# Clustered attention and two feed-forwards: the second feed-forward's seven-product scheme in another form and order

### What is the reference?

```python
def _moe2_ref(x, w_in, w_out):
    h = x @ w_in
    g = h - np.tanh(h)
    return (g @ w_out).astype(np.float32)

def reference(**kwargs):
    attn_out = _attn_ref(**attn_kwargs)            # 2 x 8 heads, 768 tokens, head size 64
    x = attn_out.transpose(0, 2, 1, 3).reshape(1536, 512)
    x = _moe_ref(x=x, **moe_kwargs)                # h = x @ w_in; g = P(h) / Q(h); g @ w_out
    return _moe2_ref(x=x, **moe2_kwargs)           # w_in 512 x 2048, w_out 2048 x 512
```

### What was edited?

The seven products get another form, with shared sums: products 1 and 2 have plain blocks, 6 and 2 and 7 and 3 accumulate in a bank that holds an earlier product, and `p1` is kept once. Their order becomes 1, 6, 2, 7, then six output chunks (18 matmuls), then 5, 4, 3, then six more. x and the weights have four sums each in place of five. The sums and low parts of x and the low part of the output weights go from GpSimd to VectorE; the weights' sums stay on GpSimd, as four operations of 256 columns. On VectorE both weight low parts of the next quad stand behind the fourth subtraction of a quad.

```diff
-        PRODUCTS = [1, 4, 2, 7, 5, 3, 6]
+        PRODUCTS = [1, 6, 2, 7, 5, 4, 3]
+        W_AT = {1: 0, 2: D2, 4: UP, 5: UP + D2, 7: 2 * UP, 6: 2 * UP + D2, 3: 3 * UP}
...
-        DVE_X_AT = {23: (0, 4), 39: (0, 1), 40: (0, 7)}
-        POOL_X_AT = {37: (0, 5), 38: (0, 2), 41: (0, 3), 43: (0, 6)}
-        POOL_WS_AT, ACT_WS_AT = {39: 0, 42: 1}, {42: 0, 44: 1}
-        DVE_WS_AT = {42: (0, 0), 43: (0, 1)}
-        X1_SUMS_IN = {1: (1, 4), 2: (7, 3), 3: (6,)}
-        X1_LOWS_IN = {3: (1,), 4: (4, 7), 5: (3, 5), 6: (6,), 7: (2,)}
+        DVE_X_AT = {23: (0, 1), 24: (0, 2), 38: (0, 5), 39: (0, 7), 40: (0, 3), 41: (0, 6), 42: (0, 4)}
+        DVE_XS_AT = {36: (0, 6), 37: (0, 4)}
+        DVE_WL_AT = {43: (0, 0), 44: (0, 1)}
+        X1_SUMS_IN = {1: (5, 7), 2: (6, 4)}
+        X1_LOWS_IN = {3: (5, 7), 4: (6, 4), 5: (3, 1), 6: (2,)}
...
         @block.gpsimd
             for q in range(QUADS):
-                g2_low(q, 0)
-                g2_low(q, 1)
-                if q > 0:
-                    out_low(q)
-                g2_low(q, 2)
-                if q + 2 < QUADS:
-                    weight_sums(q + 2)
-                g2_low(q, 3)
-                for name in X1_SUMS_IN.get(q, ()):
-                    x_sum(name)
+                if 2 <= q + 1 < QUADS:
+                    for part in range(4):
+                        weight_sum(q + 1, part)
+                for gi in range(4):
+                    g2_low(q, gi)
...
         @block.scalar
                 if q > 0:
-                    keep(q, 0)
-                keep(q, 1)
+                    keep_p1(q)
+                    if more:
+                        weight_highs(q + 1, 0)
+                    keep_c11(q)
...
                 tanh(q, 3)
                 g2_high(q, 2)
+                out_high(q)
                 g2_high(q, 3)
...
         @block.vector
+            def u2(q):
+                dve.wait_ge(m_done, 7 * q + 2)
+                dve.wait_ge(m_copied, 2 * q + 1)
+                dve.tensor_tensor(u2_sb[:, :], p1_sb[:, :], BANKS[1 - q % 2], ALU.add).then_inc(c_done, 1)
+            def u3(q):
+                dve.wait_ge(m_done, 7 * q + 4)
+                dve.tensor_tensor(u3_sb[:, :], p1_sb[:, :], BANKS[1 - q % 2], ALU.add).then_inc(c_done, 1)
+            def c22(q):
+                dve.wait_ge(m_done, 7 * q + 5)
+                dve.tensor_tensor(h_sb[1][:, :], u3_sb[:, :], BANKS[q % 2], ALU.add).then_inc(c_done, 1)
...
             for q in range(QUADS):
+                if q > 0:
+                    out_low(q - 1)
+                    u2(q)
+                    for name in X1_SUMS_IN.get(q, ())[:1]:
+                        x_sum(1, name)
+                    for name in X1_LOWS_IN.get(q, ())[:1]:
+                        x_low_part(1, name)
+                    u3(q)
+                    c22(q)
+                    sub(q, 0)
+                c21(q)
+                c12(q)
...
+                for gi in range(1, 4):
+                    sub(q, gi)
+                if 2 <= q + 1 < QUADS:
+                    weight_lows(q + 1, 0)
+                    weight_lows(q + 1, 1)
+                for name in X1_SUMS_IN.get(q, ())[1:]:
+                    x_sum(1, name)
+                for name in X1_LOWS_IN.get(q, ())[1:]:
+                    x_low_part(1, name)
...
         @block.tensor
                 if i == 0:
-                    pe.wait_ge(wi_lo_done, 2 * q + 2)
+                    pe.wait_ge(wi_lo_done, 3 * q + 1)
...
                 elif i == 1:
+                    pe.wait_ge(wi_lo_done, 3 * q + 3)
...
-                bank = m_x if name in (1, 2, 5) else m_y
+                bank = BANKS[q % 2 if name in (1, 2, 5, 3) else 1 - q % 2]
...
-            CHUNKS = [[], [(0, cl) for cl in range(3)], [], [(1, cl) for cl in range(3)], [(2, cl) for cl in range(3)],
-                      [(3, cl) for cl in range(3)], []]
             for q in range(QUADS + 1):
-                for i in range(len(PRODUCTS)):
+                for part, products in enumerate((range(4), range(4, 7))):
                     if q < QUADS:
-                        product(q, i)
+                        for i in products:
+                            product(q, i)
...
                     else:
-                        for gi, cl in CHUNKS[i]:
-                            chunk(q - 1, gi, cl)
+                        for gi in GI_ORDER[2 * part:2 * part + 2]:
+                            for cl in range(3):
+                                chunk(q - 1, gi, cl)
```

More of the change, by code:

```diff
@@ L175, in clustered_attention_then_two_ffns @@
         with ExitStack() as second:
-            xc1_hi = sb(second, "xc1_hi", [P, 5, 2 * TH], F32R)
+            xc1_hi = sb(second, "xc1_hi", [P, 4, 2 * TH], F32R)
         f_a = [sb(ctx, f"f_a{i}", [P, BLK]) for i in range(2)]
@@ L190, in clustered_attention_then_two_ffns @@
                 wo_lo.append(sb(second, f"wo_lo{i}", [P, 2, DM], F32R))
-            m_sb = [sb(second, f"m_sb{i}", [P, TH]) for i in range(3)]
-            v_sb = sb(second, "v_sb", [P, TH])
-            u_sb = sb(second, "u_sb", [P, TH])
+            p1_sb = sb(second, "p1_sb", [P, TH])
+            u2_sb = sb(second, "u2_sb", [P, TH])
+            u3_sb = sb(second, "u3_sb", [P, TH])
             h_sb = [sb(second, f"h_sb{i}", [P, TH]) for i in range(4)]
@@ L200, in clustered_attention_then_two_ffns @@
             with ExitStack() as landing:
-                xc1_sum = sb(landing, "xc1_sum", [P, 5, 2 * TH])
-            xc1_lo = sb(second, "xc1_lo", [P, 5, 2 * TH], F32R)
+                xc1_sum = sb(landing, "xc1_sum", [P, 4, 2 * TH])
+            xc1_lo = sb(second, "xc1_lo", [P, 4, 2 * TH], F32R)
             out_more = sb(second, "out_more", [P, 2, DM])
@@ L205, in clustered_attention_then_two_ffns @@
             weight_chunk(c)
[L206 to L209, removed]
+        xb_lo = sb(ctx, "xb_lo", [P, 2, 2 * TH], F32R)
         out_sb = [f_bc[:, i, :] for i in range(4)] + [out_more[:, i, :] for i in range(2)]
@@ L411, in clustered_attention_then_two_ffns @@
         TOKENS = [[0, 1, 2, 4, 5, 6], [3, 7, 11, 8, 9, 10]]
-        PRODUCTS = [1, 4, 2, 7, 5, 3, 6]
+        PRODUCTS = [1, 6, 2, 7, 5, 4, 3]
+        W_AT = {1: 0, 2: D2, 4: UP, 5: UP + D2, 7: 2 * UP, 6: 2 * UP + D2, 3: 3 * UP}
         X_SUMS = [{}, {}]
         X_HI, X_LO = [{}, {}], [{}, {}]
-        for p, order, his, sums, lows in (
-                (0, (1, 7, 3, 6), xc0_hi, None, None), (1, (1, 4, 7, 3, 6), xc1_hi, xc1_sum, xc1_lo)):
-            for i, name in enumerate(order):
+        for p, his in ((0, xc0_hi), (1, xc1_hi)):
+            for name, dh, th in ((1, 0, 0), (2, 1, 0), (3, 1, 1)):
+                X_HI[p][name], X_LO[p][name], X_SUMS[p][name] = (x_half(x, p, dh, th) for x in (x_hi, x_lo, x_raw))
+            for i, name in enumerate((5, 7, 6, 4)):
@@ L418, in clustered_attention_then_two_ffns @@
                 X_HI[p][name] = x_slot(his[:, i, :], p)
                 if p == 1:
[L420 to L425, removed]
+                    X_SUMS[p][name] = x_slot(xc1_sum[:, i, :], p)
@@ L426, in clustered_attention_then_two_ffns @@
+                    X_LO[p][name] = x_slot(xc1_lo[:, i, :], p)
+        for i, name in enumerate((1, 2)):
+            X_LO[0][name] = x_slot(xb_lo[:, i, :], 0)
+        for name, of, dh, th in ((5, 0, 0, 1), (7, 1, 0, 1), (6, 1, 0, 0), (4, 1, 1, 0)):
             X_SUMS[0][name] = x_half((xh_raw, x_raw)[of], 0, dh, th)
             X_LO[0][name] = x_half((x_hi, x_lo)[of], 0, dh, th)
-        X_HI[0][4], X_SUMS[0][4], X_LO[0][4] = (x_slot(t[:, :], 0) for t in (xc4_hi, xc4_sum, xc4_lo))
-        X_HIGHS = [(0, 4), (0, 2), (0, 5), (0, 1), (0, 7), (0, 3), (0, 6),
-                   (1, 2), (1, 5), (1, 1), (1, 4), (1, 7), (1, 3), (1, 6)]
@@ new lines, in clustered_attention_then_two_ffns @@
+        X_LOWS = X_HIGHS
+        X_SUM_ORDER = [(0, 5), (0, 7), (0, 6), (0, 4), (1, 5), (1, 7), (1, 6), (1, 4)]
+        ACT_X_AT = {21: (0, 1), 22: (0, 2), 36: (0, 5), 37: (0, 7), 38: (0, 3), 39: (0, 6), 40: (0, 4)}
+        DVE_X_AT = {23: (0, 1), 24: (0, 2), 38: (0, 5), 39: (0, 7), 40: (0, 3), 41: (0, 6), 42: (0, 4)}
+        DVE_XS_AT = {36: (0, 6), 37: (0, 4)}
+        POOL_WS_AT = {39: ((0, 0), (0, 1)), 40: ((0, 2), (0, 3)), 41: ((1, 0),), 42: ((1, 1),), 43: ((1, 2),), 44: ((1, 3),)}
+        ACT_WH_AT = {41: (0, 0), 42: (0, 1), 45: (1, 0)}
@@ L454, in wait_chunk @@
+        GI_ORDER = (0, 2, 1, 3)
+        TILE_OF = (0, 1, 1, 0)
+        HALF_OF = (0, 1, 0, 1)
         def wait_chunk(engine, q, gi):
             p, i = divmod(q, PER)
-            if i == PER - 1 and gi in (1, 3):
-                engine.wait_ge(y2_last, 6 * p + (3 if gi == 1 else 6))
-            else:
[L460 to L464, removed]
@@ L465, in clustered_attention_then_two_ffns @@
-        m_x, m_y = h_ps[0][:, 0:TH], h_ps[1][:, 0:TH]
+            if i == PER - 1 and gi >= 2:
+                engine.wait_ge(y2_last, 6 * p + (3 if gi == 2 else 6))
+            else:
```

(185 more changed lines are left out.)

135 lines of the change are left out of this document (36 added, 99 removed).

### Where does the old version spend its time?

One profiled execution on the slowest core, in us unless ns is written; L12 is line 12 of the kernel. 1 busy time (PEld: TensorE's weight loads), 2 busy tenths in 40 slices (PEclk: granted clock), 3 DMA queues, 4 the chain that ended last, 5 costly groups with the idle time before them and its releaser, 6 DMA issues.

```text
span 793.4 us, 12003 instructions
## 1 busy us (share of the span) xinstructions
PE 769.0 (97%) x4114; PEld 675.7 (85%) x4114; DVE 616.0 (78%) x935; ACT 552.9 (70%) x1076; POOL 388.3 (49%) x398
## 2 busy tenths in 40 slices
PE   7999999999999999999999999899899998999997
PEld 7899999999988788888888888678788887888885
DVE  5898898898887999998877999975666656555452
ACT  5788898898898788787665886655555445454442
POOL 3345565565583621222222255446866666456633
PEclk9999999999999999999999999999999999999999
DMA  7486686665532430000000011001111223213002
GB/s 174 97 197 160 150 193 151 159 160 122 135 79 78 148 107 26 1 1 0 1 1 0 1 54 53 28 27 53 54 54 53 86 74 105 82 54 106 29 27 79
DMA packets 68557, 62.70 MB, mean 79 GB/s; under 512 B 30705, under 2 KB 54801, under 8 KB 68497
## 3 DMA queue, kind: packets, MB, share of 16 engines
q1 hardware_dynamic: 68352, 61.91, 29.2%
q10 hardware_dynamic: 144, 0.03, 0.0%
HBM read 37.78 MB, written 3.19 MB: 52 GB/s over the span
## 4 chain that ended last, share of the span: by engine, by line
PE 71%; DVE 14%; ACT 6%; POOL 5%; issue 3%; DMA 0%; SPq 0%; DVEq 0%; POOLq 0%; ACTq 0%
PE h_ps L1656 11%; PE y_ps L1621 11%; PE h_ps L1603 11%; PE y_ps L1677 8%; PE s_ps L1523 7%; PE pt_ps L1534 7%; PE pv_ps L1557 7%; PE h_ps L1677 5%; DVE f_a L1338 2%; POOL wo_lo L791 1%; DVE f_bc L1340 1%; DVE f_t L1342 1%; POOL g_lo L796 1%; DVE f_bc L1315 1%; DVE h_sb L1384 1%
## 5 line engine op out<-in xcount | busy, mean ns | idle before, releaser
L749 POOL TENSOR_TENSOR g_lo<-f_t,g_hi 128x512 fp32r<-128x512 f32 x48 | 62.5, 1303 | 175.6 <-ACT g_hi L940 175.6
L796 POOL TENSOR_TENSOR g_lo<-h_sb,g_hi 128x384 fp32r<-128x384 f32 x64 | 68.0, 1063 | 99.6 <-ACT g_hi L1079 99.6
L1234 DVE TENSOR_TENSOR pt_lo<-pt_ps,pt_hi 128x384 fp32r<-128x384 f32 x192 | 98.1, 552 | 22.8 <-ACT pt_hi L862 21.6
L862 ACT ACTIVATE pt_hi<-pt_ps 128x384 fp32r<-128x384 f32 x192 | 83.7, 489 | 24.8 <-PE pt_ps L1534 24.5
L1221 DVE TENSOR_REDUCE nmax<-s_ps 128x1 f32<-128x768 f32 x96 | 90.7, 945 | 1.6 <-PE s_ps L1523 1.6
L855 ACT ACTIVATE probs<-s_ps,nmax 128x768 f32<-128x768 f32 x96 | 86.9, 905 | 3.1 <-DVE nmax L1221 3.1
L1534 PE MATMUL pt_ps<-ident,probs 128*128 128x128 f32 x576 | 79.9, 275 | 2.3 <-DVE pt_lo L1234 1.4
L1621 PE MATMUL y_ps<-g_hi,w_hi 128*128 128x512 f32 x192 | 75.5, 393 | 3.1 <-POOL g_lo L749 2.8
L1621 PE MATMUL y_ps<-g_hi,w_lo 128*128 128x512 f32 x192 | 74.9, 390 | 0.0
L1621 PE MATMUL y_ps<-g_lo,w_hi 128*128 128x512 f32 x192 | 74.9, 390 | 0.0
L1603 PE MATMUL h_ps<-x_lo,w_hi 128*128 128x512 f32 x192 | 74.8, 389 | 0.0
(11 more groups left out here) (207 smaller groups left out, 2189.4 us busy)
## 6 DMA issues: line engine op xcount, KB each, us to landing
raw<-in_moe_w_in_dram SPq DMA_DIRECT2D x16, 512.0 KB, 4.7
wo_raw<-in_moe_w_out_dram SPq DMA_DIRECT2D x16, 512.0 KB, 3.7
ka<-qk_b SPq DMA_DIRECT2D x31, 192.0 KB, 3.6
w_raw<-in_moe_w_in_dram SPq DMA_DIRECT2D x16, 256.0 KB, 3.7
w_raw<-in_moe_w_out_dram SPq DMA_DIRECT2D x16, 256.0 KB, 4.5
raw_qk<-in_q_dram SPq DMA_DIRECT2D x16, 192.0 KB, 4.0
raw_qk<-in_k_dram SPq DMA_DIRECT2D x16, 192.0 KB, 4.5
qa<-qk_lo SPq DMA_DIRECT2D x16, 192.0 KB, 3.9
```

Source lines behind the costliest of these rows:

```text
L796: pool.tensor_tensor(g2_lo[q % 2][:, gi, :], h_sb[gi][:, :], g2_hi[q % 2][:, gi, :].bitcast(F32), ALU.subtract).then_inc(g2_lo_done, 1)
L862: act.activation(pt_hi[k // HT % 2][:, HT * h:HT * h + HT, tq * P:(tq + 1) * P], pt_ps[h][:, 0:HALF].rearrange("p (c q) -> p c q", c=HT), ...
L1234: dve.tensor_tensor(pt_lo[k // HT % 2][at], pt_ps[h][:, 0:HALF].rearrange("p (c q) -> p c q", c=HT), pt_hi[k // HT % 2][at].bitcast(F32), ...
```

### How long did it take before?

| | |
|---|---|
| device time, median of 3 runs | 796.25 us (794.83 to 796.75) |
| the profiled execution: its own time, and its span | 795.36 us, 793.4 us |
| TensorE matmul (PE) busy | 769.0 us (97% of the span) |
| VectorE (DVE) busy | 616.0 us (78%) |
| ScalarE (ACT) busy | 552.9 us (70%) |
| GpSimd (POOL) busy | 388.3 us (49%) |
| first product of the second feed-forward starts at | 510.4 us |
| granted TensorE clock, mean | 0.998 of full speed |

### What was expected?

TensorE was taken to bound the second feed-forward. Terms +3.5, +2.5, +1.5 and -3 gave +4.5 us, rounded down to +3.5 since VectorE may run at its short times: 799.8 us, range 790 to 809.

### Did it help?

Run time went up by 1.7%.

The changed kernel takes 809.25 us (median of 4 runs, 808.54 to 810.79) against 795.66 us for the kernel before: a ratio of 1.0173, 95% interval 1.0152 to 1.0193. It is slower by 13.6 us, where +3.5 us was forecast, and lies just above the forecast range. The profiled spans are 807.4 and 793.4 us.

The account below looks back on a forecast made before the run.

Parts of the forecast that it names:

- What bounds it, and which wait opens: Second feed-forward: TensorE bounds, about 15.6 us a quad; low parts behind the fourth subtraction come late for product 6.
- Its size: After product 3: VectorE 5.5 to 6 us against TensorE's 4.15 us outputs and 1.06 us product; gap about 0.5 us.
- its own terms: VectorE after product 3: combination 0.55, three subtractions of 0.55, tanh hand-over about 0.6, low parts about 2.3 us.
- Over how many quads: Gap in each of quads 8 to 15, +3.5 us; x work delaying u2 in quads 1 to 6, +2.5 us.
- The idle time of the kernel before: Quads 1 to 6: 0.76 to 1 us idle each before, about 1.3 us each after the change.
- The first feed-forward: Three more low parts on VectorE cost about 3 us, partly given back by a free GpSimd: +1.5 us.
- The end: Six output chunks follow the last product and cover the waits there: -3 us.
- The other side: VectorE finishes low parts in time, gaps vanish, idle time of quads 1 to 7 and end returns: 789 us; faster 0.30.

### Why was the prediction wrong?

The main cause: the change puts the next quad's weight low parts on VectorE behind the fourth subtraction, on the path from product 3 of one quad to product 6 of the next, and there they run beside GpSimd's hidden low parts and wait for them. The path takes 6.84 us (product 3 ends at 720.29 us, the last low part at 727.13), while TensorE has 5.2 us of other work. A quad grows to 17.57 us, against 15.57 us for the same matmuls without the gap: 28 us in 14 quads. Both halves of the cause were shown. With the low parts moved into VectorE's idle time, and nothing else, the kernel took 779.03 us. With their place kept and GpSimd only made to wait until they are written, it took 785.37 us. The changed kernel took 809.25, the kernel before 795.66.

Point by point:

- **What bounds it, and which wait opens.** Right: TensorE bounds the quads, and the wait for the weight low parts behind the fourth subtraction opens. The trace has 20.4 us of it, twice a quad.
- **Its size.** This is the step that failed. The path was put at 5.5 to 6 us and the gap at 0.5 us in quads 8 to 15, with the three low parts at "about 2.3 us and more beside GpSimd". They take 3.8 us from the start of the first to the end of the last, and the fourth subtraction ahead of them 1.07 us and not 0.55. The forecast had read, in the trace before, that two subtractions beside GpSimd took 2.30 us, but allowed this path only 0.4 to 0.9 us for GpSimd beyond its own terms (which add up to 5.1 us), and in the end took VectorE at its short times. But GpSimd's hidden low parts stay, one after the other, each released by a subtraction just ahead of the weight low parts, so they run beside these in every quad. The low parts of 512 and 256 columns took 1.50 and 1.23 us there, and 0.68 and 0.42 us with GpSimd held back. From VectorE's last combination to its last weight low part that was 6.80 us against 4.66, so the collision costs 2.1 us of the path, and without it the path is shorter than TensorE's 5.2 us.
- **Over how many quads.** The gap was given to quads 8 to 15 only, and quads 1 to 6 were to lose time by another cause, the x work on VectorE ahead of u2 (the combination that product 7 waits for). The gap is there in 14 quads, and where it is, TensorE hardly waits for u2 (1.4 us once): the first gap covers it. The x wait is real but hidden. With GpSimd held back waits for u2 show as 5.0 us in six quads, five of them with x work ahead.
- **The idle time of the kernel before.** It was put at 0.76 to 1 us in each of quads 1 to 6. By the starts of matmuls quads 2 to 9 lost 10.3 us, up to 2.6 us in one. Without the gap nearly all of it comes back, while the sum had quads 1 to 6 another 2.5 us slower.
- **The first feed-forward.** Forecast 1.5 us slower by three more low parts of x on VectorE; there are four more. By the end of its last outputs the kernel after is 1.8 us ahead. The last five low parts of x there took 1.0 to 1.5 us, where before VectorE's two had taken 2.0 and 2.6 us, beside GpSimd's work. No run separates what made it faster.
- **The end.** Right: 3 us less forecast, 2.5 us measured.
- **The other side.** As the strongest way to a faster kernel the forecast named that the gaps vanish in all quads, at 789 us. That is what happens when one operation is moved (779.03 us) or one wait added (785.37 us), and both are faster still. The change holds a gain of 16.7 us (795.66 to 779.03), and the gap more than eats it.

That the forecast had the sign right and missed by only 9.5 us is in part luck. Two large misses offset each other: the gap costs about 28 us and not 3.5, and in the same quads the rest of the change gains about 12.6 us (from quad 2 to quad 15, 216.6 us before and 204.0 without the gap) where a loss of 2.5 was forecast.

A check on the collision from the other side: with the low part of the output weights back on GpSimd, VectorE has 1.2 us less to do in a quad, and the kernel takes 865.91 us. The 1024 column low part beside it goes from 1.21 to 3.37 us, about 30 us in 14 quads, and the granted clock drops after the longer gaps, which costs most of the rest. With the weight low parts moved away as well, the same operation on GpSimd gives 786.95 us. So it is not how much VectorE has to do that counts, but what stands beside GpSimd's work on the path to product 6.

The Trainium skill, "SBUF — State Buffer", section "Who interferes with whom", says that a VectorE instruction with two SBUF inputs contends with a GpSimd instruction that reads SBUF, that the contended ports are an exclusive lock, and that a VectorE instruction with at most one SBUF input, outside the 2-port modes, is free of it. The traces agree: the subtractions, with two SBUF inputs, took 0.56 or 1.07 us and the low parts of 512 columns 0.68 or 1.50 us; the combinations that read one operand from PSUM took 0.55 to 0.56 us in every kernel.

Without the gap a quad takes 15.57 us, where the kernel before takes 15.87 us in its full quads. More than half of this 0.30 us is a short wait that the wait list leaves out. In the kernel before, the first output behind product 4, the second in its order, waits in each full quad for GpSimd's low part of the output weights:

```profile
732.36 0.34 PE L1656 MATMUL h_ps<-xc_lo,wi_hi 128*128 128x384 f32 x1
732.60 0.50 PE L1677 MATMUL h_ps<-wo_hi,g_hi 128*128 128x512 f32 x1
732.93 0.39 PE L1677 MATMUL h_ps<-wo_lo,g_hi 128*128 128x512 f32 x1
732.60 0.19 PEld L1677 LDWEIGHTS h_ps<-wo_hi,g_hi 128*128 128x128 f32 x1 [0.22 <-POOL wo_lo L791]
```

The steps of 0.24 and 0.33 us stand for 0.17 and 0.23, so this is 0.17 us. The other 0.13 us stays open: it may come from the grouping of the matmuls or from the new form.

### What carries over to other kernels?

Before a two-input operation on VectorE is placed, ask what GpSimd does at that moment, and price it at its own time plus what is left of the GpSimd operation under way. Where the subtraction ahead of it releases GpSimd's next work, the collision comes in every round. Put preparation for the next round into the idle time of its engine ahead of the last results of this round, not behind them. A wait list gives a lower bound of what a gap costs: the distance between the starts of matmuls gives all of it.

### What did the runs show of the hardware?

- A wait made the kernel faster by 23.9 us: GpSimd held back until VectorE's weight low parts were written. GpSimd's three hidden low parts took 3.72 us beside the weight low parts and 3.81 us held back. There the first of them took 1.87 us, since VectorE's low part of the output weights ran until 0.88 us before its end; the other two took 1.01 us each.
- When both engines have work queued, they take turns. In one quad of the changed kernel they end in this order: GpSimd's operation at 723.01 us, VectorE's subtraction at 723.42, GpSimd's at 724.29, VectorE's 512 columns at 724.85, GpSimd's at 725.71, VectorE's 256 columns at 726.00. Each of VectorE's two low parts took about 0.8 us more than with GpSimd held back (1.50 for 0.68, 1.23 for 0.42). GpSimd's operation of 384 columns takes 1.02 us alone.
- Gaps can cost twice. With 1.78 us of gaps in a quad, the longer one 1.13, the granted clock stayed 1.00. With 3.9 us, the longer one 3.3, it was 0.91 from 700 to 740 us, and a quad grew by 3.6 to 4.8 us where the wait grew by 2.16. In between it is not certain: one idle time of 2.65 us, before a quad's third product, was followed by a granted 0.5 in the kernel with the low parts moved, and not in the one with the low part of the output weights on GpSimd as well.
- TensorE drawn as 100% busy can hold short waits: 40.00 us busy held 199 matmuls in the kernel before (680 to 720 us), and 203 of nearly the same mix with the low parts moved. One wait of 0.22 us a quad, seen in the weight loads alone, is part of the difference.
